# A dense layer's second product written transposed, the router reading it directly, and the rows for the scatter turned beside the choice of experts

## The diff under test

`down` takes the weights as the operand that is loaded and g as the one that is streamed: four accumulators of 128 features by 384 tokens, 12 matmuls of 384 columns for each chunk. The semaphore of `down` counts each of the four accumulators in a group's last chunk, and ScalarE copies them one by one to `x2T`, which is now of the size of a group and lies in the attention's output of group 0. The router's products read `x2T`. TensorE then transposes `x2T` back to rows (`turn`), and VectorE (in the last group ScalarE) copies them to `x2`. GpSimd waits for those rows as well. `zeros` is no longer overwritten, and the memset that restored it is gone.

```diff
+DOWNS = FC - 1 + KD
-        x2T = zeros[:, 0:DM].rearrange("p (k n) -> p k n", k=KD)
+        x2T = xT[:, 0:GN, :].rearrange("p t k -> p (t k)").rearrange("p (k n) -> p k n", k=KD)
-        acc = [ps01[:, 0:512], ps01[:, 512:1024], ps23[:, 0:512]]
-        h_ps = [ps23[:, 512:512 + GN], ps4[:, 0:GN]]
-        x2T_ps, logits, rank = ps5, ps6[:, 0:GT * 2 * NE], ps7
+        acc = [banks[:, 512 * d:512 * d + GN] for d in range(KD)]
+        h_ps = [ps4[:, 0:GN], ps5[:, 0:GN]]
+        rows_ps = [ps6, ps4, ps5]
+        logits, rank = ps7[:, 0:GT * 2 * NE], ps7[:, GT * 2 * NE:]
@@ sync
-            sp.wait_ge(s_down, GROUPS * FC)
+            sp.wait_ge(s_down, GROUPS * DOWNS)
@@ gpsimd, scatter
                 pool.wait_ge(s_ids, g + 1)
+                pool.wait_ge(s_x2, GT * (g + 1))
@@ scalar
-            def take_x2(g):
-                act.wait_ge(s_down, FC * (g + 1))
-                wait(act, s_scat, g * (2 * GT * 16))
-                for j in range(GT):
-                    act.activation(x2[:, j, 0:DM], acc[j], ACT.Copy).then_inc(s_x2, 1)
+            def take_x2T(g):
+                wait(act, s_turned, g * GT)
+                for d in range(KD):
+                    act.wait_ge(s_down, g * DOWNS + (FC + d))
+                    act.activation(x2T[:, d, :], acc[d], ACT.Copy).then_inc(s_x2T, 1)
+
+            def take_rows(g, j):
+                act.wait_ge(s_turned, GT * g + j + 1)
+                act.activation(x2[:, j, 0:DM], rows_ps[j], ACT.Copy).then_inc(s_x2, 1)
...
-            take_x2(GROUPS - 1)
+            take_x2T(GROUPS - 1)
             noise_scale(GROUPS - 1)
+            act.wait_ge(s_scat, (GROUPS - 1) * (2 * GT * 16))
+            for j in range(GT):
+                take_rows(GROUPS - 1, j)
             gate_ratio(GROUPS - 1)
@@ vector
-            def take_x2T(g, j):
-                dve.wait_ge(s_x2T, GT * g + (j + 1))
-                dve.tensor_copy(x2T[:, :, :].rearrange("p k n -> p (k n)"), x2T_ps[:, :]).then_inc(s_x2T_sb, 1)
+            def take_rows(g, j):
+                dve.wait_ge(s_turned, GT * g + (j + 1))
+                dve.tensor_copy(x2[:, j, 0:DM], rows_ps[0]).then_inc(s_x2, 1)
...
-                    if routes and f in (1, 2, 3):
-                        take_x2T(g - 1, f - 1)
+                    if routes and f in (3, 4, 5):
+                        take_rows(g - 1, f - 3)
...
             mark_tokens(GROUPS - 1)
-            for j in range(GT):
-                take_x2T(GROUPS - 1, j)
             choose(GROUPS - 1)
-            step(dve.memset(zeros[:, 0:DM], 0.0))
             place(GROUPS - 1)
@@ tensor
-                for j in range(GT):
-                    t = slice(j * P, (j + 1) * P)
-                    mm(acc[j], g_hi[:, f % RING, t], W[:, 1, 0, c], start=f == 0, stop=False)
-                    mm(acc[j], g_hi[:, f % RING, t], W[:, 1, 1, c], start=False, stop=False)
-                    last = mm(acc[j], g_lo[:, f % RING, t], W[:, 1, 0, c], start=False, stop=f == FC - 1)
-                last.then_inc(s_down, 1)
+                g_h, g_l = g_hi[:, f % RING, :], g_lo[:, f % RING, :]
+                for d in range(KD):
+                    c = slice(f * CH + d * P, f * CH + (d + 1) * P)
+                    w_hi, w_lo = W[:, 1, 0, c], W[:, 1, 1, c]
+                    mm(acc[d], w_hi, g_h, start=f == 0, stop=False)
+                    mm(acc[d], w_hi, g_l, start=False, stop=False)
+                    last = mm(acc[d], w_lo, g_h, start=False, stop=f == FC - 1)
+                    if f == FC - 1 or d == KD - 1:
+                        last.then_inc(s_down, 1)
+
+            def turn(g, j, bank):
+                wait(pe, s_x2, GT * g + j)
                 for k in range(KD):
-                    last = pe.transpose(x2T_ps[:, k * P:(k + 1) * P], x2[:, j, k * P:(k + 1) * P], ident[:, :])
-                last.then_inc(s_x2T, 1)
+                    last = pe.transpose(bank[:, k * P:(k + 1) * P], x2T[:, k, j * P:(j + 1) * P], ident[:, :])
+                last.then_inc(s_turned, 1)
 
             def route(g, j):
-                pe.wait_ge(s_x2T_sb, GT * g + (j + 1))
+                if j == 0:
+                    pe.wait_ge(s_x2T, KD * (g + 1))
+                    wait(pe, s_routed, g)
                 for k in range(KD):
-                    last = mm(logits[:, j * 2 * NE:(j + 1) * 2 * NE], x2T[:, k, :], w_router[:, k, :],
+                    last = mm(logits[:, j * 2 * NE:(j + 1) * 2 * NE], x2T[:, k, j * P:(j + 1) * P], w_router[:, k, :],
...
             for j in range(GT):
-                transpose_x2(GROUPS - 1, j)
                 route(GROUPS - 1, j)
+            for j in range(GT):
+                turn(GROUPS - 1, j, rows_ps[j])
             ranks(GROUPS - 1)
```

More of the change, by code:

```diff
@@ L256, in build @@
         s_down = sem("s_down")
+        s_x2T = sem("s_x2T")
+        s_turned = sem("s_turned")
         s_x2 = sem("s_x2")
-        s_x2T = sem("s_x2T")
-        s_x2T_sb = sem("s_x2T_sb")
         s_logits = sem("s_logits")
@@ L367, in _ @@
             before_last = (GROUPS - 1) * FC
+            downs = (GROUPS - 1) * DOWNS
             for u in range(CPW // 2):
@@ L371, in _ @@
                 if u >= 1:
-                    sp.wait_ge(s_down, before_last + 2 * u)
+                    sp.wait_ge(s_down, downs + 2 * u)
                     load_pair(3, u - 1)
-            sp.wait_ge(s_down, GROUPS * FC)
+            sp.wait_ge(s_down, GROUPS * DOWNS)
             load_pair(3, CPW // 2 - 1)
@@ L645, in group @@
                     split_x(g)
-                    take_x2(g - 1)
+                    take_x2T(g - 1)
                 for f in range(FC):
@@ L825, in softplus @@
                                          op0=ALU.max, op1=ALU.add).then_inc(s_g, 1)
-                wait(dve, s_down, n - (RING - 1) if f >= RING else g * FC)
+                wait(dve, s_down, g * DOWNS + max(f - RING + 1, 0))
                 dve.wait_ge(s_g, n + 1)
@@ L834, in mark_tokens @@
             def mark_tokens(g):
-                dve.wait_ge(s_x2, GT * g + 1)
+                wait(dve, s_scat, g * (2 * GT * 16))
                 dve.tensor_copy(x2[:, :, DM:XW].bitcast(I32),
                                 tok[:, ds(g * GT, GT)][:, :, None].to_broadcast([P, GT, XW - DM])).then_inc(s_ids, 1)
-            def take_x2T(g, j):
-                dve.wait_ge(s_x2T, GT * g + (j + 1))
-                dve.tensor_copy(x2T[:, :, :].rearrange("p k n -> p (k n)"), x2T_ps[:, :]).then_inc(s_x2T_sb, 1)
+            def take_rows(g, j):
+                dve.wait_ge(s_turned, GT * g + (j + 1))
+                dve.tensor_copy(x2[:, j, 0:DM], rows_ps[0]).then_inc(s_x2, 1)
             def route_step(done):
@@ L1188, in down @@
                 if f == 0:
-                    wait(pe, s_x2, g * GT)
-                c = slice(f * CH, (f + 1) * CH)
-                for j in range(GT):
-                    t = slice(j * P, (j + 1) * P)
-                    mm(acc[j], g_hi[:, f % RING, t], W[:, 1, 0, c], start=f == 0, stop=False)
-                    mm(acc[j], g_hi[:, f % RING, t], W[:, 1, 1, c], start=False, stop=False)
-                    last = mm(acc[j], g_lo[:, f % RING, t], W[:, 1, 0, c], start=False, stop=f == FC - 1)
-                last.then_inc(s_down, 1)
-            def transpose_x2(g, j):
-                pe.wait_ge(s_x2, GT * g + (j + 1))
-                wait(pe, s_x2T_sb, GT * g + j)
+                    wait(pe, s_x2T, g * KD)
+                g_h, g_l = g_hi[:, f % RING, :], g_lo[:, f % RING, :]
[9 more added lines that the diff above has]
+                wait(pe, s_x2, GT * g + j)
                 for k in range(KD):
-                    last = pe.transpose(x2T_ps[:, k * P:(k + 1) * P], x2[:, j, k * P:(k + 1) * P], ident[:, :])
-                last.then_inc(s_x2T, 1)
+                    last = pe.transpose(bank[:, k * P:(k + 1) * P], x2T[:, k, j * P:(j + 1) * P], ident[:, :])
+                last.then_inc(s_turned, 1)
             def route(g, j):
-                pe.wait_ge(s_x2T_sb, GT * g + (j + 1))
+                if j == 0:
+                    pe.wait_ge(s_x2T, KD * (g + 1))
+                    wait(pe, s_routed, g)
                 for k in range(KD):
-                    last = mm(logits[:, j * 2 * NE:(j + 1) * 2 * NE], x2T[:, k, :], w_router[:, k, :],
+                    last = mm(logits[:, j * 2 * NE:(j + 1) * 2 * NE], x2T[:, k, j * P:(j + 1) * P], w_router[:, k, :],
                               start=k == 0, stop=k == KD - 1)
@@ L1230, in group @@
                             route(g - 1, f - 2)
-                        if f in (1, 2, 3):
-                            transpose_x2(g - 1, f - 1)
+                        if f in (3, 4, 5):
+                            turn(g - 1, f - 3, rows_ps[0])
                         if f == 8:
```

## The program it belongs to

```python
scores = np.where(mask, scale * np.matmul(q, k.transpose(0, 1, 3, 2)), -1e9)   # block-causal
x = softmax(scores) @ v                                     # -> (2304, 512)

h = x @ w_in                                                # 512 -> 2048
g = np.maximum(h, 0.0) + np.log1p(np.exp(-np.abs(h)))
x = g @ w_out                                               # 2048 -> 512: the second product

noisy_logits = x @ w_gate + np.log1p(np.exp(x @ w_noise)) * noise
top2 = two largest of 8;  top2_w = softmax over the two
for e in range(8):
    for k in range(2):
        mask = top2[:, k] == e
        out[mask] += top2_w[mask, k, None] * (np.maximum(x[mask] @ w1[e], 0.0) @ w2[e])
```

## Where the time went without the edit

| | |
|---|---|
| time, median of 3 | 1272.39 us |
| profiled execution | 1270.73 us, of which the span is 1268.6 us |
| TensorE matmul busy | 1181.6 us, 93% |
| VectorE, ScalarE, GpSimd busy | 503.5, 450.9, 494.1 us |
| dense matmuls, first product | 384 x 3, means 347, 339, 339 ns |
| dense matmuls, second product | 288 x 3, means 389, 394, 395 ns |
| TensorE's longest wait from 270 to 740 us | 19.5 us, for the first tile of sorted rows |

### One profiled run, no edit

The page is one execution under the profiler, slowest core; times in us unless marked ns, Lnnn a source line. Parts: engine busy times, 40 slices in busy tenths (PEclk is TensorE's granted clock), DMA queues, the critical chain, the costliest instruction groups (busy, mean ns, idle before and its releaser), DMA issues.

```text
span 1268.6 us, 21334 instructions
## 1 busy us (share of the span) xinstructions
PE 1181.6 (93%) x6587; PEld 1039.0 (82%) x6588; DVE 503.5 (40%) x1102; ACT 450.9 (36%) x820; POOL 494.1 (39%) x494
## 2 busy tenths in 40 slices
PE   5999999999999999999997289999999999999990
PEld 5999999889989999898986178888888888888870
DVE  6666666563444444544475331111111111112620
ACT  4555555433434353443432022222222222222220
POOL 7445555390010010101288379189993000006412
PEclk9999999999999999999998599999999999999995
DMA  6555444310010010101143454167411111116853
GB/s 156 164 163 146 124 129 111 122 56 1 1 51 1 8 42 0 50 0 50 52 148 115 134 166 177 41 223 258 173 49 41 41 41 41 50 41 209 281 138 53
DMA packets 84656, 122.05 MB, mean 96 GB/s; under 512 B 33408, under 2 KB 33408, under 8 KB 84608
## 3 DMA queue, kind: packets, MB, share of 16 engines
q1 hardware_dynamic: 65200, 78.09, 19.8%
q0 software_dynamic: 7168, 21.05, 5.8%
q10 hardware_dynamic: 12240, 22.30, 5.5%
HBM read 87.68 MB, written 33.72 MB: 96 GB/s over the span
## 4 chain that ended last, share of the span: by engine, by line
PE 89%; DMA 4%; DVE 3%; issue 1%; POOL 1%; ACT 1%; ACTq 0%; DVEq 0%; SPq 0%; POOLq 0%
PE ps L1120 7%; PE ps L1271 6%; PE ps L1273 6%; PE ps L1272 6%; PE ps L1297 5%; PE ps L1295 5%; PE ps L1296 5%; PE ps L1178 5%; PE ps L1180 5%; PE ps L1179 5%; PE ps L1194 5%; PE ps L1195 5%; PE ps L1193 5%; PE ps L1084 3%; DMA out<-y_back,late_tok 3%; PE ps L1281 3%
## 5 line engine op out<-in xcount | busy, mean ns | idle before, releaser
L469 POOL TENSOR_TENSOR W<-raw,W 128x512 fp32r<-128x512 f32 x160 | 207.5, 1297 | 13.3
L999 DVE TENSOR_TENSOR hT_lo<-ps,hT_hi 128x512 fp32r<-128x512 f32 x82 | 52.8, 686 | 280.2 <-ACT hT_hi L682 280.2
L487 POOL DMA_INDIRECT x_sorted<-x,rows_of x36 | 36.2, 1007 | 291.3 <-DVE rows_of L888 279.6
L467 POOL TENSOR_SCALAR W<-raw 128x512 fp32r<-128x512 f32 x160 | 102.9, 643 | 104.8 <-DMA raw<-w_all 103.5
L1271 PE MATMUL ps<-W,xs_hi 128*128 x328 | 132.8, 405 | 3.3 <-DVE xs_lo L993 3.3
L1178 PE MATMUL ps<-x_hi,W 128*128 128x384 f32 x384 | 133.1, 347 | 3.1 <-DVE g_sb L824 3.1
L824 DVE SCALAR_TENSOR_TENSOR g_sb<-ps,h_abs 128x384 f32<-128x384 f32 x96 | 53.6, 558 | 196.0 <-ACT h_abs L624 194.3
L620 ACT ACTIVATE h_abs<-ps 128x384 f32<-128x384 f32 x96 | 47.2, 492 | 234.0 <-PE ps L1180 222.1
L1295 PE MATMUL ps<-W,hT_hi 128*128 x328 | 128.4, 392 | 2.1 <-DVE hT_lo L999 2.1
L1180 PE MATMUL ps<-x_hi,W 128*128 128x384 f32 x384 | 130.4, 339 | 0.0
L1179 PE MATMUL ps<-x_lo,W 128*128 128x384 f32 x384 | 130.0, 339 | 0.0
(11 more groups left out here) (185 smaller groups left out, 2297.1 us busy)
## 6 DMA issues: line engine op xcount, KB each, us to landing
raw<-w_all SPq DMA_DIRECT2D x80, 512.0 KB, 6.3
xs<-x_sorted ACTq DMA_DIRECT2D x41, 256.0 KB, 2.7
y_packed<-y_sb ACTq DMA_DIRECT2D x40, 256.0 KB, 2.0
q_raw<-qT SPq DMA_DIRECT2D x64, 144.0 KB, 3.0
k_raw<-kT SPq DMA_DIRECT2D x64, 144.0 KB, 3.0
out<-y_high SPq DMA_DIRECT2D x18, 256.0 KB, 4.6
y_packed<-zeros SPq DMA_DIRECT2D x17, 256.0 KB, 3.0
v_sb<-v SPq DMA_DIRECT2D x32, 128.0 KB, 2.2
```

The costliest lines, as they stand in the source:

```text
L469: pool.tensor_tensor(W[:, buf, 1, at], raw[buf][c // 2][:, c % 2, :], hi.bitcast(FP32), ALU.subtract).then_inc(s_w, 1)
```

## A guess before measuring

TensorE was taken to bound the dense stage, and a chain of small steps its end. Terms of +1 (groups), -3 (first scatter) and -3 (landing) were summed to -5 us, so 1267.4 us, range 1263.0 to 1271.5 us.

## Timing with the edit

Run time stayed within half a per cent, down by 0.47%.

The changed kernel takes 1266.73 us (median of 5 runs, 1264.99 to 1269.0) against 1272.61 us of the kernel before (5 runs, 1272.14 to 1274.19): ratio 0.9953, 95% interval 0.9938 to 0.9967. That is 5.9 us less, inside the range that was given.

The account below looks back on a forecast made before the run.

Parts of the forecast that it names:

- Inside the groups nearly neutral: Dense stage's groups: each new `down` costs about 0.01 us more, so 96 chunks cost about 1 us more.
- The first scatter moves up by at most 3 us: Hand-over: GpSimd waited only 3.03 us for the rows, so the first scatter moves up to about 704 us.
- The rows were forecast some 8 us earlier: Last group's routing: logits can be ready while VectorE's table steps run, so token rows come some 8 us earlier.
- The pads go out ahead of the scatters: Hand-over: pad stores precede the scatters, taking back 2 to 4 us of the last landing's 4.3 us excess.
- The shift stays in the expert stage: Expert stage: it starts with the last landing and TensorE is busy from there, so the gain stays.
- The counter-case: Dense stage and hand-over: matmuls cost +6 us, VectorE and GpSimd slow each other, scatter gains only 1 us: about 1277 us.

## Review

### Why the prediction was right, and which of its terms were off

The prediction was 5 us faster; the runs gave 5.9 us (ratio 0.9953, 0.9938 to 0.9967). In what follows, the hand-over is the stretch between the dense stage and the first sorted tile on TensorE; GpSimd's splits are its steps that part the next stage's weights into high and low; the pads are the eight stores of zero rows.

**The main cause.** The gain is made in the hand-over, and it comes from the time at which the rows of the last group's tokens (`rows_of`) are known. Known earlier, they end GpSimd's wait ahead of the last scatter (3.03 us before, none after), and they let the pads go out 7.3 us ahead of that scatter instead of 0.85 us behind its first part, and with that the landing of its last part falls from 7.42 to 2.92 us. With the transposed product left in place and only the choice of experts held until GpSimd was done, the kernel took 1.0016 of the time before (0.9998 to 1.0034): no gain was left. The kernel before, with only VectorE's steps for the table of tiles moved behind the choice, lost the wait too, and brought its first sorted tile 2.9 us earlier without any transposed product; it took 0.9958 of the time before (0.9941 to 0.9975). How the gain divides between the wait and the landing is read from single traces; the times do not settle it.

The sum, from the first dense matmul to the first sorted tile on TensorE, in the two profiles. The forecast's +1 was for the dense stage; on this path it shows as the later end of GpSimd's splits:

| term, us | forecast | measured |
|---|---|---|
| GpSimd's last split ends (447.3, then 448.8) | +1 (dense stage) | +1.6 |
| GpSimd's wait for `rows_of` (3.03, then 0.16 of issue) | -3 | -2.9 |
| last scatter, issue to landing (7.42, then 2.92) | -3 (2 to 4) | -4.5 |
| landing to the first tile on TensorE (3.95, then 4.11) | 0 | +0.2 |
| sum | -5 | -5.7 |

**Inside the groups nearly neutral: the shorter, more numerous matmuls cost about 1 us more.** The size was right, the reason was not. The pace of the groups is read off VectorE's marking of the tokens, once in each of five groups (its first and last start). Before, then after:

```profile
L837 DVEq FUSED_REGOPS  x5: 53/53/53, 333.0 to 617.4; - x5
```

```profile
L848 DVEq FUSED_REGOPS  x5: 57/57/64, 337.2 to 622.5; - x5
```

Four groups take 284.4 us, then 285.3 us: 71.10 and 71.33 us each, 0.23 us a group more, or 1.4 us over six groups. The matmuls themselves do not make it: the 12 of a new `down` take 349.15 - 347.07 = 2.08 us, as the 9 of an old one did (the second row is what comes behind them).

```profile
347.07 0.33 PE L1202 MATMUL ps<-g_hi,W 128*128 128x384 f32 x1
349.15 0.96 PE L1220 MATMUL ps<-w_router,xT 128*128 128x16 f32 x8
```

A page of the Trainium skill, "TensorE: Matmul & The Clock Gate", section "Back-to-back issue gap", gives N / 2.4 + 2.5 ns as the gap of a single, isolated matmul of N columns; by its constant, as an estimate, 3 matmuls more in each of 16 chunks would cost 16 x 3 x 2.5 ns = 0.12 us a group. The trace does not show such a cost: from start to start the median `down` of the middle groups takes 2.081 us before and 2.080 us after. What is new in each group is a short wait of TensorE for g. Its waits for g between 270 and 740 us, before, then after (total, times, longest):

```profile
PE ps L1178 <- DVE g_sb L824: 2.9, 1, 2.9
```

```profile
PE ps L1186 <- DVE g_sb L835: 4.0, 6, 3.0
```

Beside the long wait, which both have, five of 0.2 us have come in, 1.0 us together; the prediction had no such wait, so its +1 us was met by luck. Why g comes late there was not looked into. From its first to its last matmul the dense stage grew by 0.5 us only: in the last group of the execution before, the granted clock was 0.78 and 0.88 on average in the two stretches of 5 us from 660 to 670 us, about the wait of 2.9 us, where in the changed kernel it stayed at 1.00.

**The first scatter moves up by at most 3 us, because GpSimd is splitting weights until then.** The limit was right, and the term came out at 1.3 us net: the wait went (-2.9 us), but the splits themselves ended 1.6 us later. The loads that feed them are released by TensorE's progress, and the slower groups had delayed the scatter of the group before by 1.0 us already. Most of the rest arose in the tail, where VectorE's steps for the table of tiles, which follow the choice, now run beside the last splits. Two of these take 1.46 and 1.44 us where the others take 1.26 us:

```profile
700.37 1.26 POOL L472 TENSOR_TENSOR W<-raw,W 128x512 fp32r<-128x512 f32 x1
702.30 1.46 POOL L472 TENSOR_TENSOR W<-raw,W 128x512 fp32r<-128x512 f32 x1
704.42 1.44 POOL L472 TENSOR_TENSOR W<-raw,W 128x512 fp32r<-128x512 f32 x1
```

```profile
702.27 0.36 DVE L970 TENSOR_TENSOR t_a<-t_nt,t_i 128x192 f32<-128x192 f32 x1
704.12 0.61 DVE L978 TENSOR_TENSOR t_one<-t_rows,t_nt 1x384 f32<-1x384 f32 x1
```

With the choice held back, so that VectorE stood still there, the last splits all took 1.26 us and ended 0.4 us sooner after the first dense matmul (448.45 us). The Trainium skill, "SBUF — State Buffer", section "Who interferes with whom", says that a VectorE instruction with two inputs in SBUF contends with a GpSimd instruction that reads SBUF; the 1.46 and 1.44 us beside such VectorE steps agree. That GpSimd's queue, and nothing of the routing, now sets the scatter was confirmed by issuing it two chunks sooner: it moved by 3.8 us.

The rows were forecast some 8 us earlier. Behind the first dense matmul they came at 450.0 us before and 439.6 us after, 10.4 us earlier.

**The pads go out ahead of the scatters, 2 to 4 us of the landing come back.** Right in kind, a little small: 4.5 us came back, the whole excess over a usual scatter (3.1 us). Six kernels put the pads at different places, one profiled execution each:

| kernel | first pad store, against the first scatter | last landing, us |
|---|---|---|
| before | 0.85 us behind | 7.42 |
| changed, choice held to the splits' end | 0.86 us behind | 7.63 |
| changed, scatter two chunks sooner | 0.82 us behind | 7.38 |
| before, table steps moved | 0.81 us behind | 7.28 |
| changed, pads held to the scatter's start | 0.36 us ahead | 5.80 |
| changed | 7.28 us ahead | 2.92 |

In all six the landing follows the overlap, whichever product and routing the kernel has. With the pads held to the scatter's start the time was 0.9974 of before (0.9960 to 0.9988), against 0.9953 (0.9938 to 0.9967) for the change: the intervals still touch, and the traces put the first sorted tile 3.6 us later.

**The shift stays in the expert stage.** Right: from the first sorted tile to the end both profiles take 543.9 us. The counter-case that was named (shorter matmuls that cost 6 us, and VectorE's steps and GpSimd's splits slowing each other so that the scatter gains only 1 us) came true in one point: the scatter gained only 1.3 us, though 1.0 us of that loss came from the groups and only about 0.4 us from VectorE's steps. The landing made up for it.

### What to carry to other kernels

Before a chain of small steps is shortened, look at what the engine behind it does until then: here the rows came 10.4 us earlier; the first 3 us of that ended a wait, and the rest only let other work (the stores of zero rows) get out of the way. Stores that are merely needed by the same point should be issued where the DMA engines are idle; here, beside the transfer that everyone waits for, they cost its landing 4.5 us. And a rewrite that reorders several things should be tested with one order put back at a time: what gained here was an order, not the transposed product. With VectorE's table steps moved and nothing else, the kernel took 0.9958 of the time before; with the whole rewrite, 0.9953.

### What the runs showed of the hardware that was not expected

In the kernel before, the DMA engines were busy for 90% or more of about 9 us of the hand-over. Their busy share in tenths (9 is 90% or more) and GB/s, in 40 slices of the stretch from 684 to 730 us; before, then after:

```profile
DMA  4049000000000000000006999999998101800181
GB/s 167 0 91 365 0 0 0 0 0 0 0 0 0 0 0 0 0 7 0 0 0 257 375 307 370 373 375 366 289 221 230 54 0 20 210 2 2 29 206 6
```

```profile
DMA  3949004920000000099999014665650036004500
GB/s 52 356 109 367 29 0 46 356 68 0 0 0 0 0 0 0 13 373 382 390 379 300 2 54 183 230 237 230 230 230 0 0 21 210 2 7 55 176 2 2
```

Pads and scatters together ran at up to 375 GB/s, as did the pads alone (373 to 390); the scatters alone reached 230 to 237 GB/s in a slice with the engines 40 to 60% busy, as GpSimd issues only one every 1.27 us. Together they ask for more than the engines moved in any slice (390 GB/s), and the last scatter, which took 2.92 us alone, took 7.42 us to land beside stores that were issued from other queues. The Trainium skill, "DMA: Bandwidth & Descriptors", section "Queues, rings and completion order", says that each DMA engine takes turns between the queues that have work for it; the landings of 7.3 to 7.6 us beside the pads, and of 2.92 us without them, agree with that.

TensorE's clock made profiles of single executions differ by more than half the effect. After short waits it fell to 0.50 of full speed, 1.2 GHz, earlier in some executions than in others, in code that was the same: the attention's end cost 3.3 us more in the one profile, and after the wait of 2.9 or 3.0 us in the last group the clock fell in some of the profiles only. That the profiles with the earlier fall at the attention's end are three of the four with the new dense stage, and none of the two without, may be chance; it was not settled.
